# Gather order, banks for the first tile's transposes, lag of the down projection, and placement of weight splits and argmax steps in an attention, MoE and gated-MLP kernel

### What does this kernel compute?

```python
def reference(q, k, v, centroids, moe_w_gate, moe_w1, moe_w2, moe2_w_in, moe2_w_out):
    # attention in which a query sees the keys of its own cluster; B=2, H=8, S=768, D=64, 16 clusters
    q_assign = argmax(einsum('bhsd,hcd->bhsc', q_n, c_n), -1)     # k_assign the same
    scores = where(q_assign[..., :, None] == k_assign[..., None, :], scale * (q @ k.T), -1e9)
    x = (softmax(scores) @ v) as rows of 512                       # 1536 rows
    # mixture of 8 experts, one per row
    expert_idx = argmax(x @ moe_w_gate, axis=1)
    out[mask_e] = gate_w * (relu(x[mask_e] @ w1[e]) @ w2[e])       # 512 -> 1024 -> 512
    # gated MLP
    h = out @ w_in                                                 # 512 -> 2048
    return (h * tanh(softplus(h))) @ w_out                         # 2048 -> 512
```

### What was edited?

The block fetches are issued during the first expert's six chunks, in a group after them, and in a second group after the next expert's chunks, where they had been one after each chunk until all were issued. The three transposes of the first MLP tile go to three banks instead of one, ScalarE copies them before it splits the first output-weight chunks, and VectorE's last two input-weight splits come after the tile's. The down projection runs four steps behind. The later output-weight chunks are split one in each step instead of one in every second. The router's first argmax is issued in five parts among two heads' operations.

```diff
+        ps_turn = [ps_tr, ps_in[2], ps_in[3]]
         NTILE = NTT // TT
+        LAG = 4
         STEPS = NTILE * FC2
...
-            for k in range(AHEAD):
-                take(k)
-                if k >= 2:
-                    took(k - 1)
-            k = AHEAD
+            k, seen = 0, 1
+            FETCHED = NTT + 2
+
+            def landed(upto):
+
+                nonlocal seen
+                while seen < upto:
+                    took(seen)
+                    seen += 1
+
+            def fetch(count):
+
+                nonlocal k
+                for _ in range(count):
+                    take(k)
+                    k += 1
+                    landed(k - 2)
+
+            fetch(4)
             for q in range(1, E + 1):
                 for c in range(pool_chunks(q)):
                     low_chunk(q, q % 2, c)
-                    if k < SLOTS:
-                        take(k)
-                        took(k - 1)
-                        k += 1
-                        if k == SLOTS:
-                            took(k - 1)
-                            pool.sem_inc(slot_ready, 2)
+                    if q == 1:
+                        fetch(1)
+                if q == 1:
+                    fetch(FETCHED - k)
+                    landed(k)
+                if q == 2:
+                    fetch(SLOTS - k)
+                    landed(k)
+                    pool.sem_inc(slot_ready, 2)
...
-                if s < FC2 and s % 2 == 0 and s // 2 + 2 < CHUNKS:
-                    low_chunk(E + 1, 1, s // 2 + 2)
-                if s >= FC2 and 4 <= s % FC2 < 4 + TT:
-                    row = (s // FC2 - 1) * TT + s % FC2 - 4
+                if s + 2 < CHUNKS:
+                    low_chunk(E + 1, 1, s + 2)
+                if s >= FC2 and LAG + 1 <= s % FC2 < LAG + 1 + TT:
+                    row = (s // FC2 - 1) * TT + s % FC2 - LAG - 1
                     scatter(row, acc_saved, row + 1)
                 pool.wait_ge(gh_made, s + 1)
...
-            high(E + 1, 1, w_out, None, range(2))
             total = act.value_load(table[0:1, E:E + 1], min_val=1, max_val=BLOCKS - 2)
             act.wait_ge(x_loaded, total * 16 + 16)
+            act.wait_ge(y_saved, total)
 
...
-                               ps_tr[:].rearrange("p (c n) -> p c n", c=KC)).then_inc(x2h_done, 1)
+                               ps_turn[a if n == 0 else 0][:].rearrange("p (c n) -> p c n", c=KC)).then_inc(x2h_done, 1)
...
             for a in range(TT):
                 x2_high(0, a)
+            high(E + 1, 1, w_out, None, range(2))
...
-                if n == 0 and f % 2 == 0 and f // 2 + 2 < CHUNKS:
-                    high(E + 1, 1, w_out, None, (f // 2 + 2,))
+                if n == 0 and f + 2 < CHUNKS:
+                    high(E + 1, 1, w_out, None, (f + 2,))
...
-            def choose(b):
+            def choose(b, parts):
...
+                for part in parts:
+                    if part == 0:
+                        if b == 0:
+                            dve.wait_ge(router_consts, 1)
+                        dve.wait_ge(lg_taken, (b + 1) * KC)
+                        step(nc.vector.reduce_max(lg_mx[:, bt], mine, AX.X))
+                    elif part == 1:
+                        nc.vector.tensor_tensor(lg_exp[:, bt, :], mine, last(lg_mx[:, bt], E), ALU.subtract
+                                                ).then_inc(lg_shift, 1)
+                        step(nc.vector.tensor_tensor(lg_eq[:], mine, last(lg_mx[:, bt], E), ALU.is_ge))
+                    elif part == 2:
+                        step(nc.vector.tensor_tensor(lg_id[:], lg_eq[:], mid(iota_e[:], T), ALU.mult))
+                    elif part == 3:
+                        step(nc.vector.tensor_reduce(lg_mn[:, bt], lg_id[:], AX.X, ALU.min))
+                    else:
+                        step(nc.vector.tensor_tensor(hot[:, :, bt].rearrange("p e t -> p t e"), mid(iota_e[:], T),
+                                                     last(lg_mn[:, bt], E), ALU.is_equal))
...
                     row_maxima(n, 2)
                 if turn_m:
                     sim_first(m)
+                if i == H + 1:
+                    choose(0, (0,))
+                elif i == H + 3:
+                    choose(0, (2,))
                 if turn_n:
                     row_maxima(n, 3)
                 if turn_m:
                     sim_least(m)
+                if i == H + 1:
+                    choose(0, (1,))
+                elif i == H + 3:
+                    choose(0, (3,))
                 if turn_n:
                     row_maxima(n, 4)
+                if i == H + 3:
+                    choose(0, (4,))
+                if turn_n:
                     row_maxima(n, 5)
                     cap(n)
                 if group_of(i) is not None:
                     lg_take(group_of(i))
                 if turn_m:
                     sim_hot(m)
-                if i == H + 1:
-                    choose(0)
...
-            choose(1)
+            choose(1, range(5))
...
-            over_blocks(dve, block_dve, next_low)
+            with dve.Fori(0, E // 2 - 1) as ep:
+                for par in range(2):
+                    expert_blocks(dve, block_dve, ep * 2 + par, par, ep)
+                    next_low(par, ep)
+            expert_blocks(dve, block_dve, E - 2, 0, E // 2 - 1)
+            next_low(0, E // 2 - 1)
+            expert_blocks(dve, block_dve, E - 1, 1, E // 2 - 1)
...
-                                        ps_tr[:].rearrange("p (c n) -> p c n", c=KC),
+                                        ps_turn[a if n == 0 else 0][:].rearrange("p (c n) -> p c n", c=KC),
...
             for a in range(TT):
                 x2_low(0, a)
+            next_low(1, E // 2 - 1)
...
-                if n >= 1 and f == 2:
+                if n >= 1 and f == LAG - 1:
                     save_acc(n - 1)
...
             def turn_tile(n, a):
-                if n * TT + a >= 1:
+                if n >= 1:
 
                     pe.wait_ge(x2_ready, n * TT + a)
+                dst = ps_turn[a if n == 0 else 0]
...
                 for c in range(KC):
-                    ins = nc.tensor.transpose(ps_tr[:, c * P:(c + 1) * P], x[:, row, c * P:(c + 1) * P], ident[:])
+                    ins = nc.tensor.transpose(dst[:, c * P:(c + 1) * P], x[:, row, c * P:(c + 1) * P], ident[:])
...
-                if s >= 3:
-                    down2(s - 3)
-            for s in range(STEPS - 3, STEPS):
+                if s >= LAG:
+                    down2(s - LAG)
+            for s in range(STEPS - LAG, STEPS):
```

More of the change, by code:

```diff
@@ L374, in split_taken, with expert_blocks, over_blocks @@
                 eng.wait_ge(lo_done, m - 1)
-        def over_blocks(eng, body, between=None):
+        def expert_blocks(eng, body, e, par, ep):
+            first = eng.value_load(table[0:1, bass.ds(e, 1)], min_val=0, max_val=BLOCKS - 3)
+            end = eng.value_load(table[0:1, bass.ds(e + 1, 1)], min_val=1, max_val=BLOCKS - 2)
+            with eng.Fori(first, end) as g:
+                body(g, par, ep)
+        def over_blocks(eng, body):
             with eng.Fori(0, E // 2) as ep:
                 for par in range(2):
[L380 to L386, removed]
+                    expert_blocks(eng, body, ep * 2 + par, par, ep)
         def expert_chunk(e, c):
@@ L588, in _ @@
             pool.wait_ge(x_stored, 16 * NH // 2)
-            AHEAD = 4
-            for k in range(AHEAD):
-                take(k)
-                if k >= 2:
-                    took(k - 1)
-            k = AHEAD
+            k, seen = 0, 1
[12 more added lines that the diff above has]
+            fetch(4)
             for q in range(1, E + 1):
```

### What did one profiled run look like?

One profiled execution on the slowest core, in us unless ns is written; L12 is line 12 of the kernel. 1 busy time (PEld: TensorE's weight loads), 2 busy tenths in 40 slices (PEclk: granted clock), 3 DMA queues, 4 the chain that ended last, 5 costly groups with the idle time before them and its releaser, 6 DMA issues. The chain is left out here.

```text
span 868.9 us, 12293 instructions
## 1 busy us (share of the span) xinstructions
PE 811.5 (93%) x4247; PEld 661.3 (76%) x4248; DVE 575.3 (66%) x1076; ACT 334.9 (39%) x499; POOL 358.9 (41%) x281
## 2 busy tenths in 40 slices
PE   5999999998999999977999999778889999999994
PEld 5877777776777769855888888677778988988993
DVE  5766767768576626535665556458878778778774
ACT  1234334343333331233333333155455555545552
POOL 2444455655450003777655566034422322322323
PEclk9999999999899999988999999979999999999998
DMA  6223433244120005767666567341000000000000
GB/s 170 80 55 93 137 99 97 79 123 133 50 60 10 19 16 173 242 230 254 213 200 215 193 229 228 111 181 49 0 1 1 37 1 0 37 1 1 37 1 36
DMA packets 51423, 84.60 MB, mean 97 GB/s; under 512 B 17008, under 2 KB 23152, under 8 KB 51376
## 3 DMA queue, kind: packets, MB, share of 16 engines
q1 hardware_dynamic: 33200, 37.26, 14.7%
q10 hardware_dynamic: 15696, 38.61, 13.6%
q0 software_dynamic: 2480, 8.13, 2.6%
HBM read 59.59 MB, written 10.49 MB: 81 GB/s over the span
## 5 line engine op out<-in xcount | busy, mean ns | idle before, releaser
L584 POOL TENSOR_TENSOR w_lo<-stage,w_hi 128x1024 fp32r<-128x1024 f32 x56 | 132.9, 2397 | 92.9 <-ACT w_hi L722 86.9
L621 POOL TENSOR_TENSOR g_lo<-t_g,g_hi 128x384 fp32r<-128x384 f32 x64 | 65.4, 1021 | 196.5 <-ACT g_hi L765 196.5
L1188 PE MATMUL ps_o<-probs,v 128*65 128x384 f32 x384 | 141.1, 490 | 0.0
L722 ACT CAST w_hi<-stage 128x1024 fp32r<-128x1024 f32 x72 | 74.7, 1047 | 167.7 <-POOL w_lo L584 92.5
L673 ACT ACTIVATE probs<-ps_s 128x768 f32<-128x768 f32 x96 | 77.9, 811 | 134.9 <-PE ps_s L1177 134.9
L875 DVE TENSOR_REDUCE row_max<-ps_w 128x1 f32<-128x768 f32 x92 | 86.5, 954 | 49.2 <-PE ps_w L1235 49.0
L1473 PE MATMUL ps_in<-x_hi,w_hi 128*128 128x384 f32 x256 | 86.8, 339 | 1.5 <-DVE x_lo L1093 1.5
L1490 PE MATMUL ps_acc<-w_hi,g_hi 128*128 128x512 f32 x192 | 77.6, 404 | 11.2 <-ACT g_hi L765 8.5
L1473 PE MATMUL ps_in<-x_lo,w_hi 128*128 128x384 f32 x256 | 86.7, 339 | 0.0
L1473 PE MATMUL ps_in<-x_hi,w_lo 128*128 128x384 f32 x256 | 86.5, 338 | 0.0
L1188 PEld LDWEIGHTS ps_o<-probs,v 128*65 128x65 f32 x384 | 50.6, 138 | 39.2 <-issue 36.2
(11 more groups left out here) (212 smaller groups left out, 1752.6 us busy)
## 6 DMA issues: line engine op xcount, KB each, us to landing
stage<-in_moe_w_dram ACTq DMA_DIRECT2D x56, 512.0 KB, 3.9
zkq<-in_kq_dram SPq DMA_DIRECT2D x16, 384.0 KB, 3.3
q<-k SPq DMA_DIRECT2D x32, 192.0 KB, 3.4
x_in<-xb SPq DMA_DIRECT2D x17, 256.0 KB, 4.0
y_rows<-y_sb SPq DMA_DIRECT2D x16, 256.5 KB, 2.8
stage<-in_moe_w_dram SPq DMA_DIRECT2D x8, 512.0 KB, 4.5
stage<-in_moe_w_in_dram ACTq DMA_DIRECT2D x8, 512.0 KB, 4.8
stage<-in_moe_w_out_dram ACTq DMA_DIRECT2D x8, 512.0 KB, 4.3
```

The lines of the kernel that those rows point to most:

```text
L584: nc.gpsimd.tensor_tensor(w_lo[par][:, c, :], stage[:, c % STAGES, :], w_hi[par][:, c, :].bitcast(F32), ALU.subtract).then_inc(w_ready, 1)
L621: nc.gpsimd.tensor_tensor(g_lo[s % 2][:], t_g[:], g_hi[s % 2][:].bitcast(F32), ALU.subtract).then_inc(g_ready, 1)
L722: nc.scalar.copy(w_hi[par][:, c, :], stage[:, c % STAGES, :]).then_inc(w_hi_done, 1)
L1188: ins = nc.tensor.matmul(ps_o[0:D + 1, a, 0:HALF], v1[h % 3][:, j, 0:D + 1], probs[j % 2][:, a * HALF:(a + 1) * HALF], start=(j == 0), sto ...
```

### How long did it take before?

| | before |
|---|---|
| time, median of 3 runs | 875.66 us (871.14 to 875.91) |
| the profiled execution: its time, and its span | 870.95 us, 868.9 us |
| mean granted clock of TensorE, share of full | 0.979 |
| TensorE matmul, busy | 811.5 us, 93% |
| VectorE, busy | 575.3 us, 66% |
| GpSimd, busy | 358.9 us, 41% |
| ScalarE, busy | 334.9 us, 39% |

### What did the forecast say?

TensorE, busy for 93% of the span, was taken to bound the kernel. The terms, 5 + 6 + 2.5 + 3 = 16.5 us off the median of 875.66 us, gave about 860 us, range 852 to 868.

### Faster or slower?

Change in run time: -1.5%.

| | before | after |
|---|---|---|
| time, median of 4 runs | 875.65 us (871.14 to 875.91) | 861.26 us (860.22 to 861.84) |
| ratio, 95% interval | | 0.9846 [0.9813, 0.988] |
| the profiled execution: time and span | 870.95 us, 868.9 us | 860.22 us, 858.2 us |
| TensorE matmul, busy | 811.5 us | 809.0 us |

A forecast was written before the change was run, and what follows sets the result against it.

The forecast's parts named there:

- That TensorE's idle time decides: Whole kernel: TensorE is busy for 93% of the span, so its idle time counts; the change acts on five waits.
- The first MLP step 8 us earlier, 3 of them given back, 5 left: Head of gated MLP: three banks start step 0 about 8 us earlier; a delayed first gate returns 3, leaving 5.
- The fetches at the short expert, 6 us: Short expert: moving fetches from between GpSimd's splits takes 5 us off two TensorE waits, 1 us off slow matmuls.
- The argmax, 2.5 us: One attention head's scores: the argmax delays them 3.4 us; spread out, it should give back 2.5 us.
- The lag and the spacing of the output chunks, 2 us: Down projection's waits for the gate's high part, 8.5 us: one more step of slack gains 2 us, despite consecutive splits.
- 1 us at the end: At the end: a further 1 us gained, stated without more detail.
- The strongest way to the other side: Gated MLP and experts: six output chunks starve the gate, grouped fetches delay the third expert's weights; all gain lost, about 877 us.

### Why was the prediction right, and where its terms were wrong?

The main cause of the measured outcome, 14.4 us less, is that waits of TensorE were taken away in two halves of nearly the same size. With only the argmax and the order of fetches changed, the kernel took 0.9921 of the time before (866.90 us); with only the gated MLP changed, 0.9918 (866.11 us): about 7 us each, where the prediction had 8.5 and 8.

That the sum came out as near as 860 us is in part luck. Put back one at a time, the four parts are worth 3.0 (the MLP's head), 2.3 (fetches), 4.2 (argmax) and -2.5 us (lag and chunk spacing), 7.0 us and not 16.5. The rest is in no term: the parts of the MLP are worth 5.6 us together and 0.5 singly, which no step of the prediction foresaw, and some 4 us lie between the kernel before as it was timed and the faster execution from whose trace the terms were priced.

- **That TensorE's idle time decides: right.** The time outside its matmuls fell from 57.4 to 49.2 us between the two traces (span less busy time), 8.2 of the 10.7 us; the other 2.5 are shorter matmuls, at a mean granted clock of 0.985 instead of 0.979.
- **The first MLP step 8 us earlier, 3 of them given back, 5 left: the size of what is given back was wrong.** Between the last expert matmul and the first up projection passed 4.0 us instead of 11.8, so 7.8 were won. But with the old head put back alone the kernel took 864.28 us, only 3.0 us more than the changed one. What is given back is a wait of 7.5 us ahead of the fifth up projection. Of the two causes that the prediction named for it, one is there: output chunks stand ahead of the first gate on ScalarE. The other isn't: VectorE's last two weight splits were done when step 0 arrived, and VectorE then idled for 5.86 us. The cause missed at this place is GpSimd, whose splits the prediction held against the later steps alone: VectorE's operation in the first gate took 2.37 us beside one. When ScalarE's copy was moved to the end of the step, the first exponential came 2.4 us earlier and the time fell by only 1.2 us, since VectorE then met GpSimd's splits in two operations (2.45 and 2.37 us instead of 0.56).
- **The fetches at the short expert, 6 us: the term was too large.** Behind an expert with few rows TensorE waits for the next one's weights. The mechanism is the forecast one: without fetches between them GpSimd's weight splits follow each other at 2.36 us, and in the traces the two waits fell from 5.8 and 5.6 to 1.8 and 4.6 us. With the old order put back alone the kernel took only 2.3 us more, 863.60 us. Two things were missed. VectorE splits the next expert's last two chunks ahead of its relu, so most of the second wait stays. And the fetches moved into GpSimd's idle time don't end with their issue: in two traces with the new order, in which the router ran at the full clock and TensorE came to the short expert some 2 us sooner behind the first fetch, the splits stood 4.8 and 5.7 us behind a fetch's landing, and the two waits were 5.6 and 3.0 us, and 5.4 and 3.1. With the old order and the router at the full clock they were 6.3 and 4.3 us.
- **The argmax, 2.5 us: somewhat too small, by a working that left out both sides.** In one piece again, alone, it cost 4.2 us (865.41 us). The prediction counted the 3.4 us of the wait and left out the clock: behind a wait of 3.55 us, 7.2 us ran at a mean granted clock of 0.58, most of it at the lower of the two levels, and that head, from its first scores to the next head's, took 22.0 us instead of the 19.0 in the kernel with the argmax spread. It also set no price on what the spread argmax costs: two heads later, where TensorE now waits 1.4 and 0.5 us for masks, a head took 19.8 us instead of 16.9. Nor did it ask why so few operations hold up a head for so long. In fact two of the argmax's operations of 0.20 us took 1.7 us, each beside an operation of GpSimd and ending with it; in the trace of the kernel before there were three:

```profile
207.85 1.24 DVE L935 TENSOR_TENSOR lg_exp<-lg,lg_mx 128x48 f32<-128x48 f32 x1
...
209.24 1.72 DVE L938 TENSOR_TENSOR lg_id<-lg_eq,iota_e 128x48 f32<-128x48 f32 x1
...
211.24 1.62 DVE L940 TENSOR_TENSOR hot<-iota_e,lg_mn 128x48 f32<-128x48 f32 x1
```

The Trainium skill, "SBUF — State Buffer", section "Who interferes with whom", states that a VectorE instruction with two SBUF inputs contends with a GpSimd instruction that reads SBUF; the trace agrees, with VectorE's operation ending 0.06 us behind GpSimd's both times with the argmax put back in one piece. Spread out, the same operations took 0.20 to 0.23 us.
- **The lag and the spacing of the output chunks, 2 us, and 1 us at the end: wrong.** With a lag of three alone the time was 861.46 us, so the lag is worth nothing that can be told from noise (0.2 us by the medians, 1.7 by the ratios to the kernel before); the wait moves from the fifth up projection to the first down projection. With a chunk in every second step alone the kernel was 2.7 us faster (858.57 us) than the changed one. For the end nothing was won: the last up projection stands 21.3 us ahead of the end in both traces.
- **The strongest way to the other side** was that six output chunks in a row starve the gate and that the grouped fetches delay the third expert's weights. Both happen, and cost part of the gain instead of all: the chunks 2.7 us by the medians, and the fetches by their landing ahead of the next splits.

What stays open: the intervals of the ratios overlap with that of the changed kernel in every run that undoes a single part (the argmax's barely, 0.9874 against 0.988), so the single prices are known to some 2 to 3 us; the two halves stand clear of it. That the spacing helps under the old head (2.6 us, together with the lag) and costs under the new one is shown by medians alone; why it turns is read from the traces (TensorE's first four steps took 16.1 us with the chunk in each step, 12.8 without, both under the new head) and wasn't taken apart further. Why three of the four timed executions of the kernel before took 875.65 to 875.91 us and the traced one 870.95 is not explained. One candidate is the router: with the argmax and the fetches put back, a trace had it at a granted clock of 0.52 (this window view, column after the busy times), and it took 30.1 us from the last scores to the first expert matmul, 4.5 us more than in the trace of the kernel before. No such execution of that kernel itself was traced.

```profile
338.00:348.00 10.00, 10.00 (x49) 9.95 (x48) 4.16 (x17) 1.05 (x1) 7.09 (x6) 0.52 0.49 152
```

### What carries over to other kernels?

Price a wait of TensorE with what follows it: the stretch at the lower clock can cost nearly as much again as the wait (here 3.0 us behind 3.55). Before work is moved out of the way of one wait, look at which engine's program order it enters, and at what that engine owes to the first step behind it; here 7.8 us won at a stage's head left 3.0. And parts that act on the same late operation must be tried together and apart: by the medians their prices did not add, and one changed its sign.

### What did the runs show of the hardware?

- **A low clock without a long wait.** In five of the seven traces with the argmax spread, the 22 filler transposes in the router took 4.26 to 4.29 us instead of 2.62 (mean granted clock 0.62 around them in the changed kernel's, most of it at the lower of the two levels), though TensorE had waited no longer than 0.4 us since the attention's last scores; in the other two, with the same program on TensorE up to there, they took 2.62 us. The same five lost some 1.5 us in attention: from 246 to 262 us their granted clock was 0.89, against 1.00 in the two, behind the same waits of 1.4 and 0.5 us. What tells the five from the two is not shown; the two reached their first scores about 1 us later. The router's loss is not the execution's: in the changed kernel's trace, among the five, TensorE waited 6.4 us at the short expert, and in the one of the two with the same fetches 8.6, so that from the first scores to the last expert matmul they took 523.6 and 523.2 us.
- **VectorE beside GpSimd.** An operation of two SBUF inputs and 384 columns took 0.56 us alone and 0.83 to 2.66 us when it met one of GpSimd's weight splits (2.4 us). In all 58 such meetings in the gated MLP of the ten traces it ended 0.41 or 0.42 us behind the split, however long it had stood. One of 48 columns took 0.20 us alone and 1.7 us beside GpSimd. So the price is what is left of GpSimd's operation, not a share of VectorE's own.
